# The gate's column sums behind the fourth Strassen product, their normalisation last in VectorE's unit

## The edit

Five of the eight steps stood behind T2 on TensorE, and on VectorE between the `relu_lo` of quarter 12 and that of quarter 21, ahead of the third drain. They now stand behind P4 on TensorE, and on VectorE behind the third drain and the `relu_lo` of quarter 21. The three steps behind P7 stay. The bank is the same, and the wait of P5 for it follows the new name.

```diff
-    SK_AT = [(1, "T2"), (2, "P7"), (2, "T2"), (3, "T2"), (4, "P7"), (4, "T2"), (5, "T2"), (6, "P7")]
+    SK_AT = [(1, "P4"), (2, "P7"), (2, "P4"), (3, "P4"), (4, "P7"), (4, "P4"), (5, "P4"), (6, "P7")]
...
                         result_21(V, v)
                         relu_lo(V, v, "12")
-                        if first and (U, "T2") in SK_AT:
-                            sk_step(SK_AT.index((U, "T2")))
                         if drains:
                             drain_z(e, half, u, 2, first)
                         relu_lo(V, v, "21")
+                        if first and (U, "P4") in SK_AT:
+                            sk_step(SK_AT.index((U, "P4")))
...
                     elif name == "P5":
                         pe.wait_ge(t12_done, U)
-                        if isinstance(s, int) and (U - 2, "T2") in SK_AT:
-                            pe.wait_ge(sk, 8 * SK_AT.index((U - 2, "T2")) + 5)
+                        if isinstance(s, int) and (U - 2, "P4") in SK_AT:
+                            pe.wait_ge(sk, 8 * SK_AT.index((U - 2, "P4")) + 5)
```

## The computation

```python
def _moe2_ref(x, w_gate, w1, w2):          # x 1152x512, 8 experts, F = 1024
    logits = x @ w_gate
    P = np.exp(logits - logits.max())
    for _ in range(8):
        P /= P.sum(1, keepdims=True) + 1e-09
        P /= P.sum(0, keepdims=True) + 1e-09
        P *= N / E
    for e in range(E):
        h = np.maximum(x @ w1[e], 0.0)
        out += P[:, e:e + 1] * (h @ w2[e])
```

## Where the time went without the edit

| | |
|---|---|
| time, median of 3 | 1125.86 us |
| profiled execution: its own time, its span | 1125.23 us, 1123.4 us |
| granted TensorE clock, mean | 0.998 |
| TensorE matmul busy | 1107.1 us, 99% |
| TensorE weight load busy | 1006.5 us, 90% |
| VectorE busy | 706.6 us, 63% |
| ScalarE busy | 502.3 us, 45% |
| GpSimd busy | 433.2 us, 39% |
| TensorE's share of the chain that ended last | 95% |
| column sums (L1707) | between 383.2 and 445.0 us |

### Profiler output for the unedited kernel

How to read it: one execution, slowest core, us unless ns; L and a number is a source line. 1 busy time by engine, 2 the same in 40 slices (tenths; PEclk the granted TensorE clock), 3 DMA queues, 4 the chain that set the end, 5 groups by cost and what they waited for, 6 DMA issues and landing times.

```text
span 1123.4 us, 21542 instructions
## 1 busy us (share of the span) xinstructions
PE 1107.1 (99%) x7114; PEld 1006.5 (90%) x7114; DVE 706.6 (63%) x1359; ACT 502.3 (45%) x1126; POOL 433.2 (39%) x487
## 2 busy tenths in 40 slices
PE   6999999999999999999999999999999999999998
PEld 4888899999998888998998999989989899898997
DVE  6998743373357786666756567575665656657564
ACT  5888765585566332532333323333233333333331
POOL 5988700000216242443424425244252442524421
PEclk9999999999999999999999999999999999999999
DMA  4343112002001011101111011110111111111001
GB/s 109 90 105 99 40 67 75 1 1 77 0 1 57 28 49 39 57 20 57 57 37 56 19 56 56 37 55 20 56 56 37 39 35 56 43 40 48 19 10 76
DMA packets 65934, 52.79 MB, mean 47 GB/s; under 512 B 32480, under 2 KB 53984, under 8 KB 65888
## 3 DMA queue, kind: packets, MB, share of 16 engines
q1 hardware_dynamic: 65456, 52.13, 15.3%
q10 hardware_dynamic: 432, 0.07, 0.0%
HBM read 49.83 MB, written 2.36 MB: 46 GB/s over the span
## 4 chain that ended last, share of the span: by engine, by line
PE 95%; DVE 2%; issue 1%; POOL 1%; DMA 0%; ACT 0%; SPq 0%; ACTq 0%; POOLq 0%; DVEq 0%
PE ps_y L1464 40%; PE ps_h L1464 27%; PE ps_g L1464 17%; PE ps_o L1464 5%; PE ps_p L1502 2%; PE ps_s L1478 2%; DVE zl L1226 1%; PE ps_y L1696 1%; PE ps_s L1464 0%; DMA k_nat<-in_k_dram 0%; PE ps_t L1445 0%; PE ps_t L1456 0%; PE ps_t L1449 0%; POOL prob L594 0%; PE ps_s L1481 0%
## 5 line engine op out<-in xcount | busy, mean ns | idle before, releaser
L889 ACT ACTIVATE zh<-h 128x256 fp32r<-128x256 f32 (+1 forms) x256 | 112.4, 444 | 332.5 <-POOL h L667 133.3
L1464 PE MATMUL ps_y<-w2c_h,zh 128*128 128x512 f32 x512 | 202.3, 395 | 0.2 <-DVE zl L1226 0.2
L1464 PE MATMUL ps_y<-w2c_l,zh 128*128 128x512 f32 x512 | 201.8, 394 | 0.0
L1464 PE MATMUL ps_y<-w2c_h,zl 128*128 128x512 f32 x512 | 199.3, 389 | 0.0
L662 POOL TENSOR_TENSOR h<-u,p 128x256 f32<-128x256 f32 (+1 forms) x64 | 57.0, 890 | 354.6 <-DVE u L1203 354.6
L1226 DVE SCALAR_TENSOR_TENSOR zl<-h,zh 128x256 fp32r<-128x256 f32 (+1 forms) x256 | 171.4, 674 | 7.2 <-ACT zh L889 7.1
L1464 PEld LDWEIGHTS ps_y<-w2c_h,zl 128*128 128x128 f32 x512 | 96.2, 188 | 21.9
L1464 PEld LDWEIGHTS ps_y<-w2c_h,zh 128*128 128x128 f32 x512 | 96.5, 189 | 13.9 <-DVE zl L1226 0.4
L1464 PEld LDWEIGHTS ps_y<-w2c_l,zh 128*128 128x128 f32 x512 | 96.6, 189 | 11.8
L1353 DVE SCALAR_TENSOR_TENSOR acc<-ps_y,weight,acc 128x512 f32<-128x512 f32 x112 | 82.2, 743 | 37.2 <-PE ps_y L1464 37.2
L667 POOL TENSOR_TENSOR h<-h,p 128x256 f32<-128x256 f32 (+1 forms) x64 | 60.9, 951 | 100.9 <-DVE h L1214 100.9
(11 more groups left out here) (243 smaller groups left out, 3051.6 us busy)
## 6 DMA issues: line engine op xcount, KB each, us to landing
rc<-in_moe_w_dram SPq DMA_DIRECT2D x64, 512.0 KB, 3.7
out_dram<-acc SPq DMA_DIRECT2D x9, 256.0 KB, 2.0
q_nat<-in_q_dram SPq DMA_DIRECT2D x16, 128.0 KB, 2.5
k_nat<-in_k_dram SPq DMA_DIRECT2D x16, 128.0 KB, 2.9
v_nat<-in_v_dram SPq DMA_DIRECT2D x16, 128.0 KB, 2.4
raw<-in_moe_w_in_dram SPq DMA_DIRECT2D x8, 256.0 KB, 3.0
raw<-in_moe_w_out_dram SPq DMA_DIRECT2D x8, 256.0 KB, 3.1
raw<-in_moe_w_in_dram SPq DMA_DIRECT2D x1, 2048.0 KB, 7.6
```

Source lines behind the costliest of these rows:

```text
L889: act.activation(z_place(u, quarter, 0), rows, ACT.Relu).then_inc(e_hi, 1)
L1464: last = pe.matmul(dst, a[x], b[y], start=start and i == 0, stop=stop and i == 2)
```

## On the chip

New time over old: 0.9968, so close to no change.

The changed kernel took 1122.12 us (median of 7 runs, 1121.89 to 1123.62) against 1125.81 us before: a ratio of 0.9968, 95% interval 0.9957 to 0.998. A second measurement of the same kernel on another occasion gave 1123.08 us against 1125.87 us, ratio 0.9978 (0.9968 to 0.9987). So the change is worth 2.8 to 3.7 us, 0.2 to 0.3%.

A forecast was written before the change was run, and what follows sets the result against it. TensorE, losing time to VectorE in the first expert, was taken to set the pace. Gains of 2.9 + 1.4 less 0.5 make 3.8 us, taken as 3.3 us for overlap: 1122.6 us, range 1121.6 to 1124.8.

The forecast's parts named there:

- the 1.4 us that the ones products were to return: At the ones product, the fourth product ahead covers short waits; about 0.6 of 2.0 us stays, in unit 4.
- the 0.5 us to be given back at the seventh product: In units after drains, the seventh product newly waits 0 to 0.3 us for the partial sum, some 0.5 us in all.
- The 0.5 us taken off for overlap: Part of a weight-load wait is hidden under the matmul in flight, so 3.3 us was taken instead of 3.8 us.
- TensorE is the path, and its waits for VectorE are what can be won: In the first expert TensorE is almost always busy and loses to VectorE; behind it TensorE sets the pace, passing gains on.
- All 2.9 us of wait at the first output product vanish: At a unit's first output product, the last relu difference comes about 2.6 us earlier, so all 2.9 us of wait go.
- The two gains simply add: 2.9 us at the first output product and 1.4 us at the ones product were summed, less 0.5 us: 3.8 us.
- The bank is read half a microsecond ahead of the fifth product that reuses it: Bank c, before the next unit's fifth product, needs only the step's first reduction, read half a microsecond ahead.
- The way to a slower kernel: The later step holds bank c or partial sums in four units, 1 us or so each: 1126.8 us; no separate chance given.

The follow-up runs named there:

- the two kernels measured twice: The changed kernel (1122.12 and 1123.08 us), and it with unit 4's P7 step moved behind P4 of unit 6 and some rows behind the next partial sum (1121.40 us twice).

## Review

### Why the prediction was right

The forecast was 1122.6 us, from 1121.6 to 1124.8; measured were 1122.12 us and, later, 1123.08 us against 1125.8 us. The main cause: five times VectorE's eight small normalisation operations stood ahead of the relu difference that TensorE's first output product of the next unit needed, and in four of these places that product came late, 3.1 us in all by the starts of the matmuls. Placed behind it, with TensorE's program left as it was, they alone gave 2.2 us (1123.55 us; 2.38 us in the stretch of the trace that holds the steps). Moving only TensorE's column sums behind the fourth product gave 0.6 us (1125.13 us; 0.70 us in the stretch). Together 3.11 us of that stretch went, 87.97 to 84.86 us, and the 661.6 us behind it did not change. The mechanism was forecast rightly. In the sum, the 1.4 us that the ones products were to return was too much (0.8 us returned) and the 0.5 us to be given back at the seventh product too little (0.8 us). The 0.5 us taken off for overlap happened to make up for a good part of both, so that the number came this near is in part luck.

- **TensorE is the path, and its waits for VectorE are what can be won.** Right. Instruction count and busy times stayed, and the stretch behind the steps kept its length to the tenth of a microsecond.
- **All 2.9 us of wait at the first output product vanish.** Right: no such wait is left. In time it was a little more. These 2.9 us are idle time of the weight loads; by the starts of the matmuls 3.1 us were lost in the four places, since the first matmul after such a wait also delays the next by 0.1 us.
- **Part of a weight-load wait is hidden under the matmul in flight, 0.5 us in all.** Right as an effect, but none of it lay at the first output product. It lay at the ones products, the matmuls that form the column sums.
- **The ones product keeps 0.6 of 2.0 us, so 1.4 us return.** Right as a wait: 0.5 us of weight-load idle was left, all in unit 4. As time it was too large: the ones products came 1.2 us late before and 0.4 us late after, so 0.8 us returned. That the wait left was made by the normalisation step behind the seventh product of the same unit, just ahead of the sum it waits for, was shown by moving that step to unit 6: the wait went, and the stretch lost 0.53 us.
- **The two gains simply add.** In the numbers yes, 0.70 + 2.38 against 3.11 us, but in part by chance. TensorE's part alone gave back 0.24 us as a longer wait at the next output product, and VectorE's part alone 0.35 us as a longer wait at a ones product. Together these two losses went, and 0.6 us of others came, at the seventh and the fifth product from unit 3 into 4.
- **About 0.5 us comes back at the seventh product, in the units after drains.** Too small, and the place in part wrong. From unit 1 into 2, a unit with drains, the partial sum was ready 0.48 us ahead. The stalls were 0.28 us from unit 2 into 3, which has no drains, and 0.36 us from unit 3 into 4; with the late start of the matmul behind each they cost 0.8 us. I had read the order of VectorE in one unit only, into 320-column products. In these two places the next products have 256 columns and start 0.12 instead of 0.15 us apart, so the seventh comes sooner: from the step's start TensorE would have reached it after 3.53 us from unit 2 into 3, against 4.28 us from unit 1 into 2, while VectorE needed 3.67 and 3.80 us to the end of the partial sum. With four of the eight operations put behind the partial sum both stalls vanished, and the stretch was 0.82 us shorter.
- **The bank is read half a microsecond ahead of the fifth product that reuses it.** Only in part: 0.9 us ahead in unit 1 into 2 (the reduction ended at 386.63, the product began at 387.55), but 0.14 us in unit 3 into 4 (413.21 and 413.35), where matmuls are otherwise 0.12 us apart and the product came 0.09 us late. The forecast had this wait at nothing. With two more drains ahead of the step TensorE stood 1.13 us there; that kernel took 1123.56 us.

The way to a slower kernel, stalls of a microsecond in four units, needed that kind of delay in each; it occurred in one unit, and only when the step was put behind all drains.

### What to carry to other kernels

Where a side computation is laid between the work of a full engine's partner, place it right behind the last result that the full engine waits for, not at the first moment its own input is there; then look, in each unit with its own widths, at the next result that engine wants. Splitting the side work around that result gave another 0.8 us here. To tell effects of 0.1% apart, measure the stretch between two landmarks in the trace: in the two kernels measured twice it repeated to 0.02 us, where whole times scattered by a microsecond. And weigh a wait of TensorE by the distances between the starts of its matmuls: weight-load idle of 2.0 us at the ones products was 1.2 us of time, 2.9 us at the first output products 3.1 us.

### What the hardware showed that was not expected

Some of VectorE's operations lasted longer while GpSimd was at work. In the changed kernel one relu difference over 256 columns took 2.16 us beside a GpSimd operation that ended at 411.85, and the next, with GpSimd idle, 0.41 us; an addition over 8 columns took 0.46 us beside GpSimd and 0.17 us without:

```profile
386.17 0.93 POOL L651 TENSOR_TENSOR ws<-rc,ws 128x256 f32<-128x256 f32 x1
...
386.66 0.46 DVE L1321 TENSOR_SCALAR sk_col<-sk_col 128x8 f32<-128x8 f32 x1
...
409.45 2.40 POOL L655 TENSOR_TENSOR w1c_l<-ws,w1c_h 128x1024 fp32r<-128x1024 f32 x1
...
409.97 2.16 DVE L1226 SCALAR_TENSOR_TENSOR zl<-h,zh 128x256 fp32r<-128x256 f32 x1 [0.50 <-ACT zh L889]
...
412.65 0.41 DVE L1226 SCALAR_TENSOR_TENSOR zl<-h,zh 128x256 fp32r<-128x256 f32 x1
...
413.24 0.17 DVE L1321 TENSOR_SCALAR sk_col<-sk_col 128x8 f32<-128x8 f32 x1
```

Each stretched operation ends behind GpSimd's (387.12 behind 387.10, and 412.13 behind 411.85), while the reduction that reads PSUM took 0.22 to 0.23 us in all eight steps. The Trainium skill, page "SBUF — State Buffer", section "Who interferes with whom", says that a VectorE instruction with two SBUF inputs contends with a GpSimd instruction that reads SBUF, and that the ports they share are an exclusive lock. The rows of the relu difference, which has two SBUF inputs, agree. The addition has one, so that sentence does not cover it; its rows stand for themselves. No run here changed GpSimd's work, so that this delay is what makes the step late in unit 3 is read from the rows and not tested.
